# Two buffers for two of a pair's four differences, finer waits for the blocks' fp32 copies, and the last weights split earlier

**Profile.** How to read it: one execution, slowest core, us unless ns; L and a number is a source line. 1 busy time by engine, 2 the same in 40 slices (tenths; PEclk the granted TensorE clock), 3 DMA queues, 4 the chain that set the end, 5 groups by cost and what they waited for, 6 DMA issues and landing times. The chain is left out here.

```text
span 931.6 us, 14996 instructions
## 1 busy us (share of the span) xinstructions
PE 882.8 (95%) x5356; PEld 841.6 (90%) x5356; DVE 599.0 (64%) x1371; ACT 403.1 (43%) x997; POOL 216.5 (23%) x340
## 2 busy tenths in 40 slices
PE   9999999999999999999999999788989989898996
PEld 6889999999999999999999988788888989888896
DVE  6678986478775597764422465557656565765656
ACT  3764554235443255542231344454443525444352
POOL 4744342034330243311040068800000000000000
PEclk9999999999999999999999999999999999999999
DMA  9912220212200402100510286020210040001001
GB/s 262 345 52 65 59 58 27 77 39 84 59 27 1 115 27 78 38 27 1 190 32 26 78 278 221 34 102 1 102 52 1 1 153 1 1 1 52 1 0 52
DMA packets 23869, 65.64 MB, mean 70 GB/s; under 512 B 1825, under 2 KB 13729, under 8 KB 21089
## 3 DMA queue, kind: packets, MB, share of 16 engines
q1 hardware_dynamic: 22352, 54.43, 18.4%
q0 software_dynamic: 1440, 10.23, 2.9%
HBM read 48.14 MB, written 16.52 MB: 69 GB/s over the span
## 5 line engine op out<-in xcount | busy, mean ns | idle before, releaser
L1351 DVE SCALAR_TENSOR_TENSOR hl<-bank,hh 128x384 fp32r<-128x384 f32 x96 | 53.4, 556 | 110.1 <-ACT hh L877 110.1
L1574 PE MATMUL bank<-u2h,w3h 128*128 128x384 f32 x288 | 99.8, 347 | 15.1 <-ACT raw_h L964 15.0
L877 ACT ACTIVATE hh<-bank 128x384 fp32r<-128x384 f32 x96 | 47.1, 491 | 130.4 <-PE bank L1576 130.1
L1574 PE MATMUL bank<-nh,w1h 128*128 128x384 f32 x288 | 101.8, 354 | 0.2 <-DVE nl L1308 0.2
L1574 PE MATMUL pair<-w2h,hh 128*128 128x384 f32 x288 | 101.3, 352 | 0.0
L1575 PE MATMUL bank<-u2l,w3h 128*128 128x384 f32 x288 | 97.8, 339 | 0.0
L1576 PE MATMUL bank<-u2h,w3l 128*128 128x384 f32 x288 | 97.7, 339 | 0.0
L1575 PE MATMUL pair<-w2l,hh 128*128 128x384 f32 x288 | 96.9, 337 | 0.0
L1576 PE MATMUL bank<-nh,w1l 128*128 128x384 f32 x288 | 96.9, 336 | 0.0
L1576 PE MATMUL pair<-w2h,hl 128*128 128x384 f32 x288 | 96.9, 336 | 0.0
L1575 PE MATMUL bank<-nl,w1h 128*128 128x384 f32 x288 | 96.8, 336 | 0.0
(11 more groups left out here) (252 smaller groups left out, 2328.5 us busy)
## 6 DMA issues: line engine op xcount, KB each, us to landing
qkap<-qka SPq DMA_DIRECT2D x15, 1011.5 KB, 6.2
vt<-v SPq DMA_DIRECT2D x16, 288.0 KB, 7.1
raw_a<-w_ch SPq DMA_DIRECT2D x6, 768.0 KB, 10.1
mid<-u SPq DMA_DIRECT2D x8, 576.0 KB, 2.8
out<-sumt SPq DMA_DIRECT2D x12, 384.0 KB, 2.3
xr<-mid SPq DMA_DIRECT2D x7, 576.0 KB, 4.9
spill<-u2h SPq DMA_DIRECT2D x6, 576.0 KB, 6.9
spill<-u2l SPq DMA_DIRECT2D x6, 576.0 KB, 7.9
```

What stands on the lines that cost most here:

```text
L877: act.activation(hh[:, s % 4, :], bank[s % 2][:, 0:HALF], ACT.Relu).then_inc(s_hhi, 1)
L1351: dve.scalar_tensor_tensor(out=hl[:, s % 4, :], in0=bank[s % 2][:, 0:HALF], scalar=0.0, in1=hh[:, s % 4, :].bitcast(F32), op0=ALU.max, op1 ...
L1574: pe.matmul(out_ap, wh, rh, start=first, stop=False)
```

**Timings so far.**

| what | value |
|---|---|
| median of three runs | 933.34 us |
| time of the profiled execution | 933.45 us |
| its span in the trace | 931.6 us |
| TensorE busy | 882.8 us (95%) |
| VectorE busy | 599.0 us (64%) |
| ScalarE busy | 403.1 us (43%) |
| GpSimd busy | 216.5 us (23%) |
| TensorE busy in 640 to 670, 670 to 700, 760 to 820 us | 28.64 of 30, 26.34 of 30, 55.48 of 60 us |

**Reference program.**

```python
def _moe2_ref(x, w_tok1, w_tok2, w_ch1, w_ch2):
    xt = x.transpose(0, 2, 1)
    h = np.maximum(xt @ w_tok1, 0.0) @ w_tok2
    u = x + h.transpose(0, 2, 1)
    h2 = np.maximum(u @ w_ch1, 0.0) @ w_ch2
    return (u + h2).astype(np.float32)
```

**Modification.** T1 and T4 get two buffers each, used by even and odd pairs, so T1, T4 and their high parts wait for the products of the pair before the last and no longer for those of the last. `block_raw` waits, block by block, for those differences of the pair before that read the block, not for all four. T4 is computed before T3, and the high and low parts follow in this order. The nine slots of the second layer's weights get their high parts, in ScalarE's order, three ahead of the `split_u2` of element 2 and one behind them, four ahead of those of element 3 and one behind them (before: four and five behind them), and five of the nine low parts go from GpSimd to VectorE, three of them in the mixing and two behind it. The diff, without the context:

```diff
     wcs = sb("wcs", [P, 9, NP, P], o)
-    t4h = sb("t4h", [P, HALF], o + CW, F32R)
-    t4l = sb("t4l", [P, HALF], o + CW + HALF * 4, F32R)
-    t4s = sb("t4s", [P, HALF], o + CW + HALF * 4); o += 2 * XB
+    t4_at = o + CW; o += 2 * XB
     vt += [sb(f"vt{i + 2}", [P, NC, PW], o + i * VB) for i in range(2)]
...
     raw_h = sb("raw_h", [P, 4, HALF], o); o += 4 * HB
-    t1h_ = sb("t1h_", [P, HALF], o, F32R); o += HB
-    t1l_ = sb("t1l_", [P, HALF], o, F32R)
-    t1s = sb("t1s", [P, HALF], o); o += HB
-    assert o <= 4 * MB
+    assert o + 2 * HB <= 4 * MB
+    t1_at, run_at = o, o_a + 4 * MB
+    t1_, t4_ = [], []
+    for sums, name, places in ((t1_, "t1", (t1_at, run_at + HB)), (t4_, "t4", (t4_at, run_at + 3 * HB))):
+        for i, at_ in enumerate(places):
+            sums.append((sb(f"{name}s{i}", [P, HALF], at_ + HB), sb(f"{name}h{i}_", [P, HALF], at_, F32R),
+                         sb(f"{name}l{i}_", [P, HALF], at_ + HB, F32R)))
...
     T1, T2, T3, T4 = range(4)
+    SUMS = (T1, T2, T4, T3)
+    W4 = (A11, A12, A22, D0, D1, S1, S2, S3, S4)
     IN_A, IN_D, IN_E, IN_F, IN_C, IN_B = 2, 3, 4, 5, 6, 7
...
-        def split_of(i, which):
+        def sum_buffer(p, i, which):
             if i in (T2, T3):
-                return (kept_s, kept_h, kept_l)[which][i - T2]
-            return ((t1s, t1h_, t1l_) if i == T1 else (t4s, t4h, t4l))[which]
-
-        def sum_buffer(p, i, which):
-
-            return split_of(i, which)[:, p % 3, :] if i in (T2, T3) else split_of(i, which)[:, :]
+                return (kept_s, kept_h, kept_l)[which][i - T2][:, p % 3, :]
+            return (t1_ if i == T1 else t4_)[p % 2][which][:, :]
...
-            def w4_lo(i):
-                pool.wait_ge(s_wch, i + 1)
+            def w4_lo(n):
+                i = W4[n]
+                pool.wait_ge(s_wch, n + 1)
                 pool.tensor_tensor(wcl[:, i, :, :], wcs[:, i, :, :], wch[:, i, :, :].bitcast(F32), ALU.subtract
...
                     w4_sum(S4, A12, S2, ALU.subtract)
-                for i in {2: range(4), 3: range(4, 9)}.get(b, ()):
-                    w4_lo(i)
+                if b == 2:
+                    for n in range(4):
+                        w4_lo(n)
             for n in range(1, B):
...
-            def w4_hi(i):
+            def w4_hi(n):
+                i = W4[n]
                 act.wait_ge(s_ws, 4)
...
                     split_x2(b + 1, 0)
+                for n in {2: range(3), 3: range(4, 8)}.get(b, ()):
+                    w4_hi(n)
                 for t in range(3):
...
                 for t in range(3, NC):
                     split_u2(b, t)
-                for i in {2: range(4), 3: range(4, 9)}.get(b, ()):
-                    w4_hi(i)
+                for n in {2: (3,), 3: (8,)}.get(b, ()):
+                    w4_hi(n)
             def block_raw(n, p, i):
...
                 act.wait_ge(s_lp, 4 * pair + i + 1)
-                act.wait_ge(s_t, 4 * pair)
+                if pair:
+                    act.wait_ge(s_t, 4 * (pair - 1) + (1, 3, 4, 4)[i])
                 act.activation(raw_h[:, i, :], bank[i % 2][:, 0:HALF], ACT.Relu).then_inc(s_raw_h, 1)
...
             def sum_hi(n, p, i):
                 pair = pair_number(n, p)
-                act.wait_ge(s_t, 4 * pair + i + 1)
+                act.wait_ge(s_t, 4 * pair + SUMS.index(i) + 1)
                 if i in (T2, T3):
                     act.wait_ge(s_ev, 9 * half_number(n, p))
-                else:
-                    act.wait_ge(s_set, pair)
+                elif pair >= 2:
+                    act.wait_ge(s_set, pair - 1)
                 act.activation(sum_buffer(p, i, 1), sum_buffer(p, i, 0), ACT.Copy).then_inc(s_thi, 1)
...
                     for i in range(4):
...
                         block_hi(n, p, i)
-                    for i in range(4):
+                    for i in SUMS:
                         sum_hi(n, p, i)
...
+            def w4_lo(n):
+                i = W4[n]
+                dve.wait_ge(s_wch, n + 1)
+                dve.tensor_tensor(wcl[:, i, :, :], wcs[:, i, :, :], wch[:, i, :, :].bitcast(F32), ALU.subtract
+                                  ).then_inc(s_wcl, 1)
+
             def add_mix(b, t):
...
                     split_x2(b + 1, 0)
+                else:
+                    w4_lo(4)
                 add_mix(b, 3)
...
                 add_mix(b, 4)
+                if b + 1 == B:
+                    w4_lo(5)
                 split_u2(b, 1)
...
                     split_x2(b + 1, 1)
+                else:
+                    w4_lo(6)
                 for t in range(3, NC):
                     split_u2(b, t)
+            for n in range(7, 9):
+                w4_lo(n)
...
                     dve.wait_ge(s_raw_h, 4 * pair + 3)
-                    dve.wait_ge(s_set, pair)
+                    if pair >= 2:
+                        dve.wait_ge(s_set, pair - 1)
                     first, second = raw_h[:, B12, :], raw_h[:, B11, :]
...
                     dve.wait_ge(s_t, 4 * pair + 2)
+                    if pair >= 2:
+                        dve.wait_ge(s_set, pair - 1)
                     first, second = sum_buffer(p, T2, 0), raw_h[:, B21, :]
...
             def sum_lo(n, p, i):
-                dve.wait_ge(s_thi, 4 * pair_number(n, p) + i + 1)
+                dve.wait_ge(s_thi, 4 * pair_number(n, p) + SUMS.index(i) + 1)
                 dve.tensor_tensor(sum_buffer(p, i, 2), sum_buffer(p, i, 0), sum_buffer(p, i, 1).bitcast(F32), ALU.subtract
...
                 block_lo(n, p, B22)
-                for i in (T2, T3, T4):
+                for i in SUMS[1:]:
                     block_sum(n, p, i)
-                for i in range(4):
+                for i in SUMS:
                     sum_lo(n, p, i)
```

**Predicted.** From 580 us on TensorE was taken to bound the kernel, with gaps, while the vector engines have slack. The terms 9.5 + 8 + 2.5 + 1 + 3 + 3 - 1 = 26 us gave 907 us, between 900 and 914.

**Outcome.** Faster: a run takes 3.8% less time than it did.

The changed kernel takes 898.3 us (median of four runs, 897.21 to 898.41) where the kernel before, beside it, takes 933.44 us (932.93 to 933.86): a ratio of 0.9621, with a 95% interval of 0.9604 to 0.9638.

A forecast was written before the change was run, and what follows sets the result against it.

The forecast's parts named there:

- the eight for the additions: TensorE's waits for VectorE's bank additions, 8.2 us: to go or nearly, as the differences end earlier; 8 us taken off.
- Which waits would go: TensorE's waits from 580 us on: B22's low part, additions and second pairs' raw_h go (9.5, 8, 3 us); first pairs' stay.
- the eight waits for B22's low part: TensorE's waits in each half's third pair, behind T1 on VectorE: all 9.5 us go with two buffers.
- the eight of the second pairs for the ReLU copies: TensorE's waits for raw_h in second pairs: they come from T1's wait and go, 3 us.
- the eight of the first pairs: TensorE's 0.95 us waits for raw_h in a half's first pair: stay, since ScalarE's order there is unchanged.
- What a wait is worth: TensorE's removed waits entered the sum at their recorded times: 9.5 us, 8 of 8.2 us, and 3 us.
- The long gaps and the clock: TensorE's long raw_h gaps and lower clock: 2.5, 1 and 3 us gained, less 1 us for VectorE's new subtractions.
- the clock: Granted clock of 0.92 over 45 us costs 3.6 us; without the long gaps some 3 us come back.
- the gap that ScalarE's five copies had made: TensorE's 3.13 us wait for raw_h, ScalarE busy with five weight copies: with one left, about 2.5 us go.
- the very first pair's gap of 1.95 us: TensorE's longer raw_h wait in the very first pair, drawn out by GpSimd's subtractions: 1 us goes.
- VectorE's new subtractions beside the mixing: The weight subtractions moved to VectorE, run beside the mixing: may cost 1 us.
- The slower way out: VectorE's five weight subtractions delay mixing and first pairs beyond all waits, differences' waits only move to ScalarE: some 937 us; slower 0.01.

**Why the prediction had the way right and the size too small.**

The prediction was a sum of 26 us, 907 us; the kernel gained 35.1 us. T1 and T4 are two of the four differences that VectorE makes of a pair's four blocks (B11 to B22).

**The main cause** of the 35.1 us is the second buffer of T1, with that of T4. The kernel before with the two buffers alone took 904.73 us against 933.02 us: 28.3 us. With T1 in one buffer VectorE stood 4.15 us ahead of T1 in the second and third pairs of a half (2.6 us in the third pairs of an element's second half), waiting for TensorE's products of the pair before. Behind T1 in VectorE's order stand B22's low part, the other differences and the additions, and TensorE waited for them three times per half. Taking T1's second buffer out of the changed kernel brought all 24 waits back (928.98 us), taking out T4's brought the eight for the additions back (910.35 us). The rest is the weights' part: alone it brought 7.8 us.

**Which waits would go: right.** The prediction took off the eight waits for B22's low part (9.5 us), the eight for the additions (8.2 us) and the eight of the second pairs for the ReLU copies (3 us), and left the eight of the first pairs at 0.95 us. So it came, but for one wait of 0.4 us for the additions; the first pairs' are 1.07 us now.

**What a wait is worth: this is the step that failed.** The sum took each of the 24 waits at its recorded idle time, 20.5 us together; with the two buffers alone 28.3 us came. These 7.8 us are the larger part of the 9.1 us missing. The profile counts idle time from the drawn end of the last matmul, 0.34 us behind its start, while matmuls without waits start every 0.17 us; and the matmul behind the first one starts 0.28 us after it. That makes 0.27 us or so per wait on top, 24 x 0.27 = 6.5 us, and with the 24 waits' recorded 21.0 us 27.5 us. Late starts for T4's parts that the list of waits does not show (its first matmul started up to 0.22 us after the last, the next 0.28 us later) add 0.05 + 0.11 us, eight times 1.3 us: 28.8 us against 28.3 measured. The period of a half bears it out: 40.79 us on average over six halves before, 37.46 us after, 3.33 us less, where the recorded idle time per half fell by about 2.5 us and 3 x 0.27 us come on top.

**The long gaps and the clock: right in kind, a little small; one term was left out.** The prediction gave 2.5 us for the gap that ScalarE's five copies had made, 1 us for the very first pair's gap of 1.95 us and 3 us for the clock, less 1 us for VectorE's new subtractions beside the mixing: 5.5 us. The weights' part alone brought 7.8 us. In the traces before and after, the gap of 3.13 us, worth 3.4 us, shrank to a late start of 0.4 us, which is 3.0 us; the very first pair's gap gave 0.9 us and the clock some 3.4 us. What the sum left out is that the earlier high parts shorten the mixing: from the end of TensorE's last wait for GpSimd in element 2, the third of four, to the second tile of the second layer it takes 21.61 us before and 19.96 us after (572.84 to 594.45 us, 573.22 to 593.18 us), 1.65 us less and not 1 us more. GpSimd begins the four low parts that it makes in element 2 at 577.57 us, not 579.99 us, since ScalarE has made the high parts by then, and so is ready 2.35 us earlier for the last element's additions; TensorE's wait of 1.4 us for the low part of the mixing's hidden layer is gone too. The run with only the high parts moved separates the two: the same stretch takes 18.94 us there, 2.7 us less than before, and moving low parts to VectorE gives 1.0 us back. So the cost of 1 us was forecast rightly, and a gain of 2.7 us had no term. With the weights' part alone the terms add up: 1.6 + 3.0 + 1.0 + 3.4 us, less 0.5 us for two waits that grew and 0.3 us from ahead of the stretch, are 8.2 us, where the profiled executions differ by 7.95 us.

The very first pair's gap came from VectorE and GpSimd together, as forecast, and a run shows how much hangs on it: with only the high parts moved the kernel gained 4.4 us, and the gap grew to 3.71 us, three of VectorE's 128 x 384 subtractions taking 6.46 us beside GpSimd's where they take 0.55 us each alone. The Trainium skill, page "SBUF — State Buffer", section "SBUF: two separate sides", says that a VectorE operation with two inputs in SBUF and a GpSimd operation that reads SBUF exclude each other for a whole instruction. The trace agrees in kind: VectorE's stretched group and GpSimd's ended within 0.4 us of each other, and without GpSimd the same operation averages 0.56 us. The mixing agrees too, but there GpSimd pays more than VectorE:

```profile
584.82 8.01 POOL L733 TENSOR_TENSOR u<-u,x2l 128x384 f32<-128x384 f32 x6
...
585.70 0.96 DVE L1465 TENSOR_TENSOR wcl<-wcs,wch 128x768 fp32r<-128x768 f32 x1
...
588.12 1.19 DVE L1465 TENSOR_TENSOR wcl<-wcs,wch 128x768 fp32r<-128x768 f32 x1
...
590.66 1.31 DVE L1465 TENSOR_TENSOR wcl<-wcs,wch 128x768 fp32r<-128x768 f32 x1
```

Three of GpSimd's six additions, each overlapping one of VectorE's subtractions of the weights, took 1.72 to 1.74 us in the changed kernel; the other three, and all six before the change, 1.00 to 1.02 us. VectorE's subtractions of 128 x 768 elements took 0.96, 1.19 and 1.31 us for the 0.95 us of one with GpSimd idle. So the overlap costs in the mixing as well, where the move of these subtractions delays TensorE by the 1.0 us above.

The granted clock was 0.83 and 0.84 over the 10 us behind the gaps of 3.13 and 1.95 us in the kernel before; in the slow stretches matmuls started 0.32 us apart, for 0.17 us, so it was the lower of the two levels, 1.2 GHz for 2.4. With the buffers alone, where both gaps stay, it was 0.83 again; with the weights' part alone, where both are gone, 1.00; with only the high parts moved, 0.52 for 3.3 us behind a gap of 3.71 us. The Trainium skill, page "TensorE: Matmul & The Clock Gate", section "What's actually happening", has the clock follow how busy TensorE has lately been; these four runs agree.

**The slower way out: did not come.** The prediction's other side, 937 us, had VectorE's new subtractions of the weights' parts hold up the mixing and the first pairs. They cost the mixing 1.0 us, which the 2.7 us from the earlier high parts outweigh; TensorE's only recorded wait in the last element's mixing is one of 0.41 us for GpSimd's additions.

**Parts of the change that did nothing, or cost.** The finer waits for the blocks' fp32 copies have no effect: with the old wait put back the kernel took 897.84 us, the same. ScalarE has in its own order already waited for all four differences, in copying them, before it comes to the next pair. And T4 before T3 probably makes the first pairs' waits 0.12 us longer, eight times, 1 us: they are 0.95 us in every run with the old order and 1.07 us in every run with the new one, the one with the old waits of the copies included. That fits the 1.0 us by which the two parts, 28.3 and 7.8 us, exceed the 35.1 us of the whole, but no run changed the order alone. The 9.1 us by which the forecast was short are thus 7.8 us for the waits' worth and 2.3 us for the weights' part, less this 1 us.

**What to carry to other kernels.**

Count a wait of a pipelined engine from start to start, not by the idle time between drawn ends: here each of 24 waits cost 0.27 us more than recorded, about a fifth of the gain, and a late start of 0.05 us cost 0.16 us with no entry at all. Where an in-order engine waits for a buffer, count what stands behind the waiting instruction in its order, to the last consumer: T4's second buffer looked useless by T4's own deadline and was worth 12 us through the additions behind it. When work moves to an earlier place, count also what then begins earlier behind it: the weights' high parts gave GpSimd its start, 2.7 us. And a finer wait is worth nothing if the same engine has already waited for more, earlier in its own stream.

**What the runs showed of the hardware.**

A 128 x 384 fp32 subtraction on VectorE, 0.55 us alone, averaged 2.15 us (6.46 us for three) beside GpSimd's subtractions of 128 x 768, four times its length. In the mixing it was GpSimd's 128 x 384 additions that grew most, from 1.0 to 1.7 us each beside one of VectorE's 128 x 768 subtractions, which took 0.96 to 1.31 us for 0.95 us.

A gap of TensorE of 1.9 us can be enough for the lower clock, and is not always: of the five gaps near it those of 2.05 us (the two buffers alone), 1.95 us (kernel before), 1.89 us (one buffer for T4) and 1.87 us (one buffer for T1) were followed by it, at 1.6 to 1.7 us each by the granted clock, that of 1.88 us (weights' part alone) was not. No wait of up to 1.54 us in the second layer of these traces was followed by it.
